# A fused attention and two-layer MLP kernel: ten resident weight chunks and a ring of two, in place of eight and a ring of four

### What is the reference?

```python
attn_out = softmax(scale * q @ k.T, block-causal) @ v        # 4 x 8 heads, 576 x 64
x = attn_out.transpose(0, 2, 1, 3).reshape(2304, 512)
h = x @ w_in                                                 # 512 x 2048
g = np.where(h >= 1, h, np.where(h <= -1, 0.0, (h + 1) ** 2 / 4))
y = g @ w_out                                                # 2048 x 512
logits = y @ phi                                             # soft MoE: 8 experts, 4 slots each
slot_out[e] = np.maximum(slot_input[e] @ w1[e], 0) @ w2[e]   # slot_input = softmax over tokens of logits, times y
out = softmax(logits, axis=1) @ slot_out
```

### What was edited?

Ten chunks stay in SBUF (12 slots in all, as before), and six pass through a ring of two. The chunks that stream are every third, 0, 3, 6, 9, 12 and 15. The splits of the last four of these come one tick later. The sixth expert tile of the MLP's weight area follows the last pair of HOME rather than the end of the MLP.

```diff
-        N_RING = 4
-        HOME = [0, 1, 2, 3, 5, 7, 9, 11]
-        STREAM = [f for f in range(FF) if f not in HOME]
+        N_RING = 2
+        STREAM = [0, 3, 6, 9, 12, 15]
+        HOME = [f for f in range(FF) if f not in STREAM]
...
-        split_w_at = {M0 + 2 * f - 5: f for f in range(FF)}
+        split_w_at = {M0 + 2 * f - (4 if f in STREAM[N_RING:] else 5): f for f in range(FF)}
+        assert len(split_w_at) == FF
...
-                    elif n < 6:
+                    elif n < 7:
                         sp.wait_ge(s_y, Y_USED(last * FF + HOME[2 * (n - 2) + 1]))
...
-            for n in range(2, 6):
+            for n in range(2, 7):
                 expert_at[second_tick(last * FF + HOME[2 * (n - 2) + 1])] = [n]
...
-            first_raw = HOME[:4] + STREAM[:1] + HOME[4:5] + STREAM[1:2] + HOME[5:6] + STREAM[2:3] + HOME[6:7]
-            first_raw += STREAM[3:4] + HOME[7:]
+            first_raw = sorted(HOME + STREAM[:N_RING])
...
-            for n in (6, 7):
-                load_expert(n)
+            load_expert(7)
```

### What does the profiler show before the change?

How to read it: one execution, slowest core, us unless ns; L and a number is a source line. 1 busy time by engine, 2 the same in 40 slices (tenths; PEclk the granted TensorE clock), 3 DMA queues, 4 the chain that set the end, 5 groups by cost and what they waited for, 6 DMA issues and landing times.

```text
span 672.6 us, 20164 instructions
## 1 busy us (share of the span) xinstructions
PE 609.5 (91%) x8154; PEld 487.2 (72%) x8154; DVE 440.5 (65%) x1264; ACT 275.9 (41%) x913; POOL 206.7 (31%) x433
## 2 busy tenths in 40 slices
PE   3468889899999999999999989999999999996974
PEld 2357777787888788787878778788788988972331
DVE  4648788778778787787676868777785434334223
ACT  5646644544544454433435433353432332220113
POOL 2769987764241332221221313222231000000000
PEclk9768989899999999999999999999999999996997
DMA  8584356685353592336572264652432799657958
GB/s 262 174 253 159 112 177 216 222 294 180 125 187 112 194 296 74 123 100 209 167 232 67 89 198 142 206 168 61 144 117 76 295 429 387 252 201 307 394 225 281
DMA packets 40909, 132.98 MB, mean 198 GB/s; under 512 B 5360, under 2 KB 11504, under 8 KB 39408
## 3 DMA queue, kind: packets, MB, share of 16 engines
q1 hardware_dynamic: 40816, 131.68, 57.2%
HBM read 118.55 MB, written 13.11 MB: 196 GB/s over the span
## 4 chain that ended last, share of the span: by engine, by line
PE 67%; DVE 11%; issue 5%; ACT 5%; DMA 4%; POOL 3%; SPq 1%; POOLq 0%; DVEq 0%; ACTq 0%
PE banks L652 9%; PE banks L630 8%; PE banks L653 8%; PE banks L654 8%; PE banks L632 8%; PE banks L631 8%; PE banks L606 7%; PE banks L586 5%; ACT prob L837 3%; DMA w_sb<-w 2%; PE banks L723 2%; DVE rest L961 2%; POOL prob L1172 2%; DVE own L943 2%; DVE g_full L993 1%
## 5 line engine op out<-in xcount | busy, mean ns | idle before, releaser
L1172 POOL TENSOR_SCALAR prob<-prob,inv 128x288 f32<-128x288 f32 (+8 forms) x288 | 133.6, 483 | 284.8 <-DVE inv L968 284.8
L630 PE MATMUL banks<-x_hi,w_hi 128*128 128x384 f32 x384 | 135.3, 352 | 3.1 <-issue 2.3
L632 PE MATMUL banks<-x_hi,w_lo 128*128 128x384 f32 x384 | 129.8, 338 | 0.0
L631 PE MATMUL banks<-x_lo,w_hi 128*128 128x384 f32 x384 | 129.5, 337 | 0.0
L837 ACT ACTIVATE prob<-banks,shift 128x288 f32<-128x288 f32 (+8 forms) x288 | 109.2, 400 | 46.9 <-DVE shift L952 39.0
L993 DVE SCALAR_TENSOR_TENSOR g_full<-g_a 128x384 f32<-128x384 f32 x96 | 57.9, 603 | 104.1 <-ACT g_a L859 103.7
L652 PE MATMUL banks<-w_hi,g_hi 128*128 128x512 f32 x288 | 118.7, 412 | 0.8 <-DVE y_tok L1009 0.6
L653 PE MATMUL banks<-w_lo,g_hi 128*128 128x512 f32 x288 | 114.6, 398 | 0.0
L654 PE MATMUL banks<-w_hi,g_lo 128*128 128x512 f32 x288 | 114.6, 398 | 0.0
L859 ACT ACTIVATE g_a<-banks,small 128x384 f32<-128x384 f32 x96 | 55.9, 583 | 141.7 <-PE banks L632 141.6
L606 PEld LDWEIGHTS banks<-prob_t,v_sb 64*64 64x64 f32 x3328 | 61.2, 141 | 37.4 <-issue 37.4
(11 more groups left out here) (96 smaller groups left out, 628.5 us busy)
## 6 DMA issues: line engine op xcount, KB each, us to landing
w_lo<-w_scr SPq DMA_DIRECT2D x40, 512.0 KB, 3.3
w_hi<-w_scr SPq DMA_DIRECT2D x40, 512.0 KB, 4.7
w_sb<-w SPq DMA_DIRECT2D x9, 2048.0 KB, 12.2
qk_sb<-qk SPq DMA_DIRECT2D x32, 384.0 KB, 5.4
w_sb<-w SPq DMA_DIRECT2D x21, 512.0 KB, 9.2
v_sb<-v SPq DMA_DIRECT2D x48, 192.0 KB, 4.2
v_sb<-v SPq DMA_DIRECT2D x32, 288.0 KB, 4.5
w_raw<-w_mlp SPq DMA_DIRECT2D x16, 512.0 KB, 4.9
```

What stands on the lines that cost most here:

```text
L630: pe.matmul(o, wh, xh, start=(c == 0), stop=False)
L631: pe.matmul(o, wh, xl, start=False, stop=False)
L632: mm = pe.matmul(o, wl, xh, start=False, stop=(c == DC - 1))
L1172: pool.tensor_scalar(v_, v_, inv[:, s, hd, n:n + 1], 1.0, ALU.mult, ALU.mult).then_inc(s_norm, 1)
```

### How long did it take before?

| What | Before |
|---|---|
| median of 3 runs (lowest to highest) | 676.17 us (675.19 to 677.63) |
| time of the profiled execution; its span | 673.92 us; 672.6 us |
| PE (TensorE) busy, share of the span | 609.5 us, 91% |
| DMA moved over the span, mean rate | 132.98 MB, 198 GB/s |
| HBM written | 13.11 MB |
| highest rate in one of 40 slices (16.8 us each) | 429 GB/s |
| the two halves of one chunk's reload are issued at, for example | 136.36 and 136.72 us |
| first expert load (2048 KB) issued, in the last unit | 530.04 us |
| reload behind the last `second` of the fifth unit issued | 533.39 us |
| rates of the slices from 588 us on | 201, 307, 394, 225, 281 GB/s |

### What was predicted before the run?

TensorE was taken to set the time until about 600 us, then a chain of expert loads; bytes were not the limit. Terms 0.5 + 4 - 2 were given as about +2, so 678 us, range 673.5 to 684.

### Did it help?

Run time went up by 0.96%.

The changed kernel takes 683.16 us (median of 6 runs, 680.13 to 686.47) against 675.62 us (6 runs): a ratio of 1.0096, 95% interval 1.0069 to 1.0123. It is slower, by about 7.5 us. The profiled execution took 681.12 us with a span of 679.8 us, 7.2 us more than the span of before. The traces compared here are single executions; run to run they differ by a few microseconds.

A forecast was written before the change was run, and what follows sets the result against it.

The forecast's parts named there:

- the first unit's later splits: In the first unit, splitting later was forecast to give or take 0.5 us; the sum left this out.
- 4 us for chunk 3 at the last boundary: At the last unit boundary: 3 us for chunk 3's reload behind a 2 MB expert tile, 1 us for a slower clock.
- the other boundaries: Unit boundaries before the last: reloads just fit where attention fills the gap, elsewhere tenths lost, about 0.5 us in all.
- 2 us less at the end: At the kernel's end, waiting on expert loads: one 2 MB tile issued a step earlier was to save 2 us.
- The steep case: Short reloads miss at most of ten boundary crossings, 1 us each, beside 4 us at the last: 688 us.

### Why the time rose, and where the prediction was wrong

**The main cause.** The change splits the last four of the streamed weight chunks one tick later, and for chunk 15 that tick made GpSimd late for TensorE. Before, GpSimd handed over the scaled q of the second unit's attention phase at 143.66 us, and TensorE's scores began at 143.71. After, the split of chunk 15 began at 133.21 in place of 129.50 us, q came at 147.03 us (146.36 + 0.67), and TensorE stood for 2.69 us and then ran 3.8 us at a granted clock of 0.55. This one step, from chunk 0 to chunk 1 of the second unit, took 10.66 us in place of 6.37, 4.3 of the 7.2 us by which the profiled spans differ. With only the four later splits put into the kernel before, the step took 10.45 us and the kernel 679.78 us against 676.01 (ratio 1.0046, 1.0016 to 1.0075). With the late splits kept but 5.6 us of GpSimd's selections (small instructions that build a constant) moved away, it took 7.14 us and the kernel 677.38 us, beside 680.57 for the changed kernel. With the ring of two kept and the splits put back, the step took 6.48 us; the kernel took 679.77 us all the same, for which the last paragraph gives what is known.

**What failed: "the first unit's later splits give or take 0.5 us".** The forecast of 678 us (673.5 to 684), no change at 0.3%, held the time of 683.16 us near the upper end of its range, and a rise of about 2 us was forecast (its terms, 0.5 + 4 - 2, make 2.5) where 7.5 us came. That the range held is luck: the sum's largest term, 4 us, came out at 1.1, its gain of 2 us did not come, and most of the rise came from a term that the sum left out. The later splits had a price without a reason. The forecast did not ask what else stands in line behind them on GpSimd: 7.6 us of selections, a normalisation, and the scaling of q with no slack. The term was 0.5 us and measured 4.3 us in the trace. The busy share of GpSimd, 31% of the span, hid this; it was full from 129.5 to 143.7 us.

**What failed: 4 us for chunk 3 at the last boundary.** The forecast gave 3 us to chunk 3's reload for landing behind a 2 MB expert tile, and 1 us to a slower clock after that. The tile went out earlier instead, at 525.93 us (530.04 before), since the queue had no reloads of other chunks to wait for in front of it. It took 9.7 us to land and was done by 535.7 us, before that reload went out at 539.49 us. It fell beside the reload of chunk 0, issued just ahead of it. The DMA queue's timeline after (start us, length us):

```profile
524.72 0.32 SPq L455 DMA_DIRECT2D w_lo<-w_scr  x1
525.08 0.43 SPq L455 DMA_DIRECT2D w_hi<-w_scr  x1
525.93 0.33 SPq L475 DMA_DIRECT2D w_sb<-w  x1
...
539.49 0.32 SPq L455 DMA_DIRECT2D w_lo<-w_scr  x1
539.85 0.43 SPq L455 DMA_DIRECT2D w_hi<-w_scr  x1
```

And TensorE's first matmul with that chunk 0:

```profile
530.84 0.44 PE L629 MATMUL banks<-x_hi,w_hi 128*128 128x384 f32 x1 [0.59 <-DMA w_hi<-w_scr]
```

That chunk's second half took 5.7 us to land, against a median of 4.7, and TensorE waited 0.59 us. The boundary cost 0.75 us for chunk 0 and 0.32 us for chunk 3, not 4 us.

**What held, barely: the other boundaries.** The forecast set the 6.3 us between the release of a ring slot and the use of its next chunk against 5.3 us for a reload, and allowed about 0.5 us lost in all. In the trace of the changed kernel no step at the first four boundaries grew because of a late reload. But from the first to the second unit chunk 0 landed only 0.14 us before TensorE began with it, and in the trace of the kernel with one reload moved TensorE waited 1.89 us for it there. The steep case, 1 us at each of ten crossings, did not come.

**What failed: 2 us less at the end.** The forecast counted on a gain there because one expert tile goes out a step earlier. It does, but the last loads are let out by the matmuls of the first expert layer as they free their space. From that layer's start to the last landing it was 34.8 us before and 34.7 after. An earlier load does not help a tail that other matmuls let out.

**Not foreseen: a longer stop in the fourth unit.** TensorE stops there behind an attention phase, about when a packet of 16 KB arrives on a DMA queue for instructions. The stop grew from 0.98 to 2.19 us, 1.2 us, with a reload of 1 MB issued 0.9 us ahead of that phase. Sending this one reload a step later, with the ring of two and the old splits, cut the stop from 2.03 to 1.36 us. That run, one trace, makes the reload a cause; that the packet of instructions is the carrier is read from its place in the traces and not tested.

**The sum and what stays open.** In the trace, 4.3 us (GpSimd), 1.2 us (the fourth unit's stop), 1.1 us (last boundary) and 0.8 us (the output at the end, unexplained) make 7.4 of 7.2 us, with small gains elsewhere. In the medians the parts do not add up: beside a changed kernel that cost 4.6 us in those runs, the later splits alone cost 3.8 us and the ring alone 3.8 us. One source of such differences, in single executions, is the clock behind stops of about 2 us: the granted clock was full behind two of them in the fourth unit in the trace of the changed kernel, and behind both of them it fell in the trace of the ring alone, which cost that trace 3.1 us. The ring's own share is not settled: with the old splits it cost 0.63% (0.38 to 0.88) on one chip, and 0.03% (-0.19 to 0.26) on another with one reload of 30 moved, more of a difference than the traces explain. The changed kernel's two medians, 683.16 and 680.57 us, are 2.6 us apart as well.

### What carries over to other kernels?

Before an instruction is moved by one slot, look at what stands behind it on its own engine until that engine next has an idle gap, and at how early its last product was ready: here 0.05 us. A low busy share over the span says nothing about this. When a ring gets smaller, check as well which other transfers its waits had been holding back, because they go out earlier.

### What did the runs show of the hardware that was not expected?

A wait of 2.69 us on TensorE was followed by 3.8 us at a granted clock of 0.55, and this added 1.55 us, more than half of the wait again. The clock fell behind this wait in all three traces that have it (2.49 to 2.69 us). Behind a shorter stop, of 2.14 to 2.16 us at one place in the fourth unit, it stayed full in four traces and was 0.57 or 0.58 over the next 4 us in three, at a price of 1.5 us. So a stop of about 2 us can cost itself alone or nearly twice that, from one execution to the next, and two single traces can differ by this and nothing else.

The 32 selections of 128x4 elements took 5.59 us on GpSimd, 0.17 us each, while the four of 128x128 before them took 1.99 us, 0.50 us each: a select of 1/32 of the size took a third of the time.

A group of 256 short TensorE instructions (128 matmuls and 128 weight loads) in 2.07 us was followed by a stop of about 1 us in the kernels without the ring of two (0.98 us before, 1.03 us with the later splits alone) and of 2.0 to 2.9 us in the four traces with it in which the 1 MB reload came just ahead; with that reload a step later it was 1.36 us.
